# Moving and reshaping the hash products of a bucketed attention kernel

## What was changed

The host hands in q and k of each head once more as one 128-row array (q in rows 0 to 63, k in 64 to 127). It is loaded by a DMA of its own into a part of `x_sb` that is free in those heads. The hash is four products with a 128x32 weight of `proj` on its diagonal blocks. They run in block 0, behind the first half of the value product, where eight products stood in block 4. VectorE takes the bits in block 1 (192 columns where there were 384), GpSimd scales them ahead of its splits, and eight DMAs place them at the end of the head, once its last scores are made. The first two heads keep the old hash. `pair_sum` moves from the constants to a late load.

```diff
@@ sync
-            def place_bits(n, r):
+            def load_pair(n):
+                sp.dma_start(pair_qk, hash_dram[bass.ds(n, 1), :, :].rearrange("a p s -> p (a s)")).then_inc(pair_in, DMA)
...
+            def place_bits(n, r, m):
                 sp.wait_ge(bits_scaled, n)
+                sp.wait_ge(scores_ready, m * TILES + TILES)
                 for j in range(NQ):
-                    sp.dma_start((stack_a2, stack_b2)[j % 2][r][D:D + QUAD, (j // 2) * HC:(j // 2 + 1) * HC].bitcast(F32),
-                                 bits[j * QUAD:(j + 1) * QUAD, :].bitcast(F32)).then_inc(bits_in[r], DMA)
+                    for w, stack in enumerate((stack_a2, stack_b2)):
+                        at = j * QUAD + w * (QUAD // 2)
+                        sp.dma_start(stack[r][D:D + QUAD // 2, j * QT:(j + 1) * QT].bitcast(F32),
+                                     bits[at:at + QUAD // 2, 0:QT].bitcast(F32)).then_inc(bits_in[r], DMA)
...
             def body(m, r, k):
-                if within(m, 1):
-                    place_bits(m + 1, 1 - r)
+                if isinstance(m, int) and m == 0:
+                    place_first_bits()
                 if within(m, 2) and (not isinstance(m, int) or m > 0):
-                    sp.wait_ge(hash_ready, m + 2)
                     sp.wait_ge(k_again, m + 2)
                     load_qk(m + 2, r, both)
+                if within(m, 3):
+                    sp.wait_ge(hash_ready, m + 3)
+                    load_pair(m + 3)
...
+                if within(m, 2):
+                    place_bits(m + 2, r, m)
@@ gpsimd
             def body(m, r, k):
+                if within(m, 2) and (not isinstance(m, int) or m > 0):
+                    pool.wait_ge(k_low, m + 2)
+                    pool.wait_ge(k_again, m + 2)
+                    scale_bits(m + 2, QT, pair_times)
...
                     low_q(m + 2, r, both)
-                    scale_bits(m + 2)
+                    if isinstance(m, int) and m == 0:
+                        scale_bits(m + 2, QT, pair_times)
+                    pool.wait_ge(q_low, m + 3)
                     pool.wait_ge(bits_scaled, m + 2)
                     low_k(m + 2, r, both)
@@ tensor
+            def pair_hashes():
+                for j in range(NQ):
+                    last = nc.tensor.matmul(pair_ps[j * QUAD:(j + 1) * QUAD, :], pair_w, pair_qk[:, j * QT:(j + 1) * QT],
+                                            start=True, stop=True)
+                last.then_inc(hash_ready, 1)
...
-                    hashing = p == TILES - 2 and within(m, 2)
-
-                    def hashes_can_run():
-                        if hashing:
-                            pe.wait_ge(qk_in[r], (k + 2) * 2 * DMA)
-                            pe.wait_ge(hash_taken, m + 2)
-                            if within(m, -1):
-                                pe.wait_ge(x_scaled, m)
-
-                    transpose_probs(m, p, hashes_can_run)
+                    transpose_probs(m, p)
                     if p == 0 and within(m, -1):
                         pe.wait_ge(v_in[1 - r], (k + r) * DMA)
                         pe.wait_ge(hash_taken, min(m + 2, HEADS) if isinstance(m, int) else m + 2)
                         times_v(m - 1, 1 - r, 0)
+                    if p == 0 and within(m, 2):
+                        pe.wait_ge(hash_taken, m + 2)
+                        pe.wait_ge(pair_in, (m + 1) * DMA)
+                        pair_hashes()
...
-                    if hashing:
-                        hashes(both)
-                    if p == TILES - 1 and within(m, -1) and not within(m, 2):
+                    if p == TILES - 1 and within(m, -1):
                         pe.wait_ge(x_scaled, m)
@@ vector
+            def take_pair_hashes():
+                nc.vector.tensor_scalar(bits[:, 0:QT], pair_ps, 0.0, pair_less, ALU.is_gt, ALU.subtract)\
+                    .then_inc(hash_taken, 1)
...
-                    if p == TILES - 2 and within(m, 2):
+                    if p == (TILES - 2 if isinstance(m, int) and m == 0 else 1) and within(m, 2):
                         dve.wait_ge(hash_ready, m + 3)
-                        dve.wait_ge(bits_in[1 - r], (k + 1) * NQ * DMA)
-                        take_hashes()
+                        dve.wait_ge(bits_in[1 - r], placed(1 - r, k))
+                        take_pair_hashes()
```

More of the change, by code:

```diff
@@ L34, with kernel_program @@
 DMA = 16
-def kernel_program(nc, qk, v, consts, phi, w1, w2, w_in, w_out, out):
+def kernel_program(nc, qk, v, hash_in, late, consts, phi, w1, w2, w_in, w_out, out):
     B, H, _, _, S = qk.shape
@@ L64, in kernel_program @@
     v_dram = v.rearrange("b h p n -> (b h) p n")
+    hash_dram = hash_in.rearrange("b h p s -> (b h) p s")
     with ExitStack() as ctx:
@@ L88, in kernel_program @@
         proj_w = const[:, P + SL:P + SL + QUAD]
-        q_scale, k_scale, bit_less, bit_times = [const[:, P + SL + QUAD + c:P + SL + QUAD + c + 1] for c in range(4)]
-        pair_sum = const[:, P + SL + QUAD + 4:P + SL + QUAD + 4 + 2 * SL]
+        q_scale, k_scale, bit_less, bit_times, pair_less, pair_times = [
+            const[:, P + SL + QUAD + c:P + SL + QUAD + c + 1] for c in range(6)]
+        pair_w = const[:, P + SL + QUAD + 6:P + SL + QUAD + 6 + QUAD]
         ones = sb("ones", [P, P])
@@ L127, in kernel_program @@
         x_flat = x_sb[:, :, :, :].rearrange("p n t f -> p (n t f)")
+        pair_qk = x_sb[:, PAIRS - 1, :, :].rearrange("p t f -> p (t f)")
         SLOTS = 12
@@ L162, in kernel_program @@
         phi_sb = small[:, 0:CH * SL].rearrange("p (c s) -> p c s", c=CH)
+        pair_sum = small[:, HC // 2:HC // 2 + 2 * SL]
         d_high = small[:, 0:SL]
@@ L189, in kernel_program @@
         hash_ps = ps[:, 6:8, 0:HC // 2]
+        QT = S // NQ
+        pair_ps = ps[:, 7, 0:QT]
         ones_set = sem("ones_set")
@@ L209, in kernel_program @@
         late_bits = sem("late_bits")
+        pair_in = sem("pair_in")
         bits_in = [sem(f"bits_in{r}") for r in range(2)]
@@ L302, in place, with placed @@
             return HALF * r + p if p < HALF else HALF + p
+        def placed(r, k):
+            return k * 2 * NQ * DMA + (NQ if r else 2 * NQ) * DMA
         def target(m, r, k, p):
@@ L439, in load_v, with place_first_bits @@
                              v_dram[bass.ds(n, 1), :, :].rearrange("a p n -> p (a n)")).then_inc(v_in[r], DMA)
-            def place_bits(n, r):
+            def load_pair(n):
+                sp.dma_start(pair_qk, hash_dram[bass.ds(n, 1), :, :].rearrange("a p s -> p (a s)")).then_inc(pair_in, DMA)
+            def place_first_bits():
+                sp.wait_ge(bits_scaled, 1)
+                for j in range(NQ):
+                    sp.dma_start((stack_a2, stack_b2)[j % 2][1][D:D + QUAD, (j // 2) * HC:(j // 2 + 1) * HC].bitcast(F32),
+                                 bits[j * QUAD:(j + 1) * QUAD, :].bitcast(F32)).then_inc(bits_in[1], DMA)
+            def place_bits(n, r, m):
                 sp.wait_ge(bits_scaled, n)
+                sp.wait_ge(scores_ready, m * TILES + TILES)
                 for j in range(NQ):
-                    sp.dma_start((stack_a2, stack_b2)[j % 2][r][D:D + QUAD, (j // 2) * HC:(j // 2 + 1) * HC].bitcast(F32),
-                                 bits[j * QUAD:(j + 1) * QUAD, :].bitcast(F32)).then_inc(bits_in[r], DMA)
+                    for w, stack in enumerate((stack_a2, stack_b2)):
+                        at = j * QUAD + w * (QUAD // 2)
+                        sp.dma_start(stack[r][D:D + QUAD // 2, j * QT:(j + 1) * QT].bitcast(F32),
+                                     bits[at:at + QUAD // 2, 0:QT].bitcast(F32)).then_inc(bits_in[r], DMA)
             w1_halves = w1.rearrange("e (h c p) n -> p (e h) c n", p=P, h=2)
@@ L460, in _ @@
             load_qk(1, 1, both_second)
+            load_pair(2)
             sp.wait_ge(hash_ready, 1)
@@ L488, in body @@
                 elif isinstance(m, int) and m == HEADS - 1:
-                    sp.wait_ge(bits_in[1], PAIRS * NQ * DMA)
+                    sp.wait_ge(bits_in[1], placed(1, PAIRS - 1))
                     sp.dma_start(phi_sb, phi.rearrange("(c p) s -> p c s", p=P)).then_inc(phi_in, DMA)
+                    sp.dma_start(pair_sum, late).then_inc(phi_in, DMA)
                     sp.wait_ge(scores_ready, HEADS * TILES)
@@ L538, in low_k, with scale_bits @@
                     .then_inc(k_low, 1)
-            def scale_bits(n):
+            def scale_bits(n, cols, times):
                 pool.wait_ge(hash_taken, n + 1)
-                nc.gpsimd.tensor_tensor(bits[:, :], bits[:, :], bit_times.broadcast_to([P, HC]), ALU.mult)\
+                nc.gpsimd.tensor_tensor(bits[:, 0:cols], bits[:, 0:cols], times.broadcast_to([P, cols]), ALU.mult)\
                     .then_inc(bits_scaled, 1)
@@ L559, in _ @@
             pool.wait_ge(k_low, 2)
-            scale_bits(1)
+            scale_bits(1, HC, bit_times)
             pool.wait_ge(bits_scaled, 1)
@@ L612, in scores, with transpose_probs @@
```

(25 more changed lines are left out.)

## What the kernel has to compute

```python
# q, k, v: (2, 8, 768, 64), proj: (64, 6)
q_bits = (np.einsum('bhsd,dk->bhsk', q, proj) > 0)
k_bits = (np.einsum('bhsd,dk->bhsk', k, proj) > 0)
q_bucket = np.sum(q_bits * powers, axis=-1)
k_bucket = np.sum(k_bits * powers, axis=-1)
mask = q_bucket[:, :, :, None] == k_bucket[:, :, None, :]
scores = scale * np.matmul(q, k.transpose(0, 1, 3, 2))
scores = np.where(mask, scores, -1000000000.0)
attn = softmax(scores)
x = attn @ v
x = _moe_ref(x, phi, w1, w2)      # soft mixture of 8 experts
out = _moe2_ref(x, w_in, w_out)   # gated network, 512 to 2048 to 512
```

## Baseline

| | before |
|---|---|
| median of three runs | 439.01 us |
| the profiled execution, its own time | 438.68 us |
| its span | 436.9 us |
| TensorE matmuls busy | 430.2 us (98%) |
| VectorE busy | 276.3 us (63%) |
| ScalarE busy | 239.6 us (55%) |
| GpSimd busy | 132.0 us (30%) |
| granted TensorE clock, mean | 1.0 |

### Its profile

The page is one execution under the profiler, slowest core; times in us unless marked ns, Lnnn a source line. Parts: engine busy times, 40 slices in busy tenths (PEclk is TensorE's granted clock), DMA queues, the critical chain, the costliest instruction groups (busy, mean ns, idle before and its releaser), DMA issues.

```text
span 436.9 us, 8327 instructions
## 1 busy us (share of the span) xinstructions
PE 430.2 (98%) x3011; PEld 320.3 (73%) x3011; DVE 276.3 (63%) x608; ACT 239.6 (55%) x480; POOL 132.0 (30%) x102
## 2 busy tenths in 40 slices
PE   8999999999999999999999999999999999999996
PEld 7777687686776877777776754468888888888885
DVE  3868776677767776676753611068986856656661
ACT  5877877778777787787864411158732321132121
POOL 2858655586556865568000000000000000000000
PEclk9999999999999999999999999999999999999999
DMA  4564554445535455356519499991000200020002
GB/s 174 172 223 136 193 195 126 168 136 191 195 117 177 132 191 200 113 178 233 190 35 331 173 360 400 401 394 58 2 1 0 98 0 2 0 96 2 0 2 96
DMA packets 28041, 64.31 MB, mean 147 GB/s; under 512 B 2928, under 2 KB 7024, under 8 KB 28016
## 3 DMA queue, kind: packets, MB, share of 16 engines
q1 hardware_dynamic: 27728, 63.38, 41.6%
q10 hardware_dynamic: 288, 0.59, 0.4%
HBM read 57.87 MB, written 3.15 MB: 140 GB/s over the span
## 4 chain that ended last, share of the span: by engine, by line
PE 93%; DVE 2%; ACT 2%; DMA 1%; issue 0%; SPq 0%; ACTq 0%; DVEq 0%
PE ps L610 17%; PE ps L632 15%; PE ps L622 13%; PE ps L902 10%; PE ps L904 10%; PE ps L903 10%; PE ps L790 3%; PE ps L811 3%; PE ps L879 3%; PE ps L600 2%; DVE low_raw L1072 1%; DMA arena<-in_qk 1%; ACT arena L929 1%; PE ps L641 1%; PE ps L675 1%; PE ps L866 1%
## 5 line engine op out<-in xcount | busy, mean ns | idle before, releaser
L1072 DVE TENSOR_REDUCE low_raw<-ps 128x1 f32<-128x768 f32 x96 | 91.6, 954 | 58.5 <-PE ps L610 58.1
L929 ACT ACTIVATE arena<-ps,exp_bias,exp_scale 128x768 f32<-128x768 f32 x96 | 95.3, 993 | 12.9 <-DVE exp_scale L1075 9.6
L610 PE MATMUL ps<-stack_b,stack_a 96*128 96x384 f32 (+1 forms) x384 | 92.0, 361 | 1.6 <-ACT arena L929 1.2
L923 ACT COPY arena<-ps 128x384 f32<-128x384 f32 x144 | 63.9, 478 | 33.9 <-PE ps L622 33.9
L610 PEld LDWEIGHTS ps<-stack_b,stack_a 96*128 96x128 f32 (+1 forms) x384 | 62.4, 189 | 25.8 <-ACT arena L929 23.7
L622 PE MATMUL ps<-const,arena 128*128 128x128 f32 x576 | 78.9, 272 | 0.4 <-ACT arena L923 0.3
L902 PE MATMUL ps<-w_high,g_high 128*128 128x512 f32 x192 | 74.8, 390 | 0.0
L904 PE MATMUL ps<-w_high,g_low 128*128 128x512 f32 x192 | 74.7, 389 | 0.0
L903 PE MATMUL ps<-w_low,g_high 128*128 128x512 f32 x192 | 74.7, 389 | 0.0
L622 PEld LDWEIGHTS ps<-const,arena 128*128 128x128 f32 x576 | 68.7, 140 | 4.4 <-ACT arena L929 0.5
L1041 ACT ACTIVATE arena<-ps 128x512 f32<-128x512 f32 x48 | 28.5, 599 | 75.0 <-PE ps L879 74.9
(11 more groups left out here) (120 smaller groups left out, 412.1 us busy)
## 6 DMA issues: line engine op xcount, KB each, us to landing
ring_lo<-in_moe_w SPq DMA_DIRECT2D x6, 2048.0 KB, 11.7
ring_lo<-in_moe_w SPq DMA_DIRECT2D x12, 1024.0 KB, 5.3
arena<-in_qk SPq DMA_DIRECT2D x31, 384.0 KB, 3.5
arena<-in_moe_w SPq DMA_DIRECT2D x3, 2048.0 KB, 8.5
ring_lo<-in_moe_w_in SPq DMA_DIRECT2D x2, 1536.0 KB, 15.3
out<-ring_lo SPq DMA_DIRECT2D x12, 256.0 KB, 2.1
arena<-in_v SPq DMA_DIRECT2D x15, 192.0 KB, 2.4
x_sb<-in_moe_w SPq DMA_DIRECT2D x2, 1024.0 KB, 6.3
```

Of the source, the lines that this page charges most:

```text
L610: last = nc.tensor.matmul(s_ps[p % 2][:, c, :], a[r][0:used, rows], b[r][0:used, cols], start=(a is stack_a1), stop=(a is stack_a2))
L923: nc.scalar.copy(probs_t[:, place(r, p), b * HALF:(b + 1) * HALF, :], ring[b].rearrange("p (a s) -> p a s", a=HALF)).then_inc(t_taken[b], 1)
L929: nc.scalar.activation(probs[:, p % 2, :].rearrange("p (c s) -> p c s", c=2), s_ps[p % 2], ACT.Exp, bias=exp_bias[:, r, p:p + 1], scale=ex ...
L1072: nc.vector.tensor_reduce(low, s_ps[p % 2], axis=AX.XY, op=ALU.min).then_inc(min_found, 1)
```

## Expected

TensorE was taken to bound the heads, except one stretch in each where scores, minimum, exponential, next scores is longer. 439.0 + 14 x 0.38 (5.3) = 444.3 us; predicted 444.2, range 441.2 to 446.8.

## On the chip

The kernel now needs 1.4% more time.

| | before | after |
|---|---|---|
| median | 439.06 us | 445.19 us (444.85 to 445.61) |
| ratio | | 1.014, 95% interval 1.0128 to 1.0152 |
| the profiled execution, its own time | 438.68 us | 444.85 us |
| its span | 436.9 us | 443.1 us |
| granted TensorE clock, mean | 1.0 | 0.999 |

The forecast was 444.2 us (its sum comes to 444.3), in a range of 441.2 to 446.8. The change costs 6.13 us.

A forecast was written before the change was run, and what follows sets the result against it.

The forecast's parts named there:

- Leaving block 4 gains nothing: Block 4 to block 0: minimum and exponential set the 3.42 us, the 0.56 us hash fits inside; removal gains about nothing.
- Entering block 0 costs the whole group: Behind block 0's value product TensorE is full, so the hash adds 0.3 to 0.5 us a head, likeliest 0.38.
- Half the instructions, the same time: Four 128x32 products still stream 192 columns in four column groups, taking nearly as long as the old 0.56 us group.
- Fourteen heads: The added hash cost is paid in 14 heads: 14 x 0.38 = 5.3 us.
- The rest of the change off the path: VectorE's halved extraction, GpSimd's scaling, eight smaller placements and the extra load per head sit in idle time.
- The strongest way to the other side: Hash delayed last block's minimum and copies; 14 x 0.2 us less, about 436.2 us; faster by over 0.2%: chance 0.09.

## Review

### Why the prediction was right, and which of its terms were off

**The main cause.** The change takes the hash products of a head out of a stretch where TensorE, once they are gone, waits for the exponential instead. It puts four in their place, in block 0, where TensorE has no wait that they could fill. Behind the first half of the value product TensorE works without a gap until the next scores, and a group of products there delays them by 0.47 us. In 13 heads that is 6.1 us of the 6.53 us that the heads lost. The change costs 6.13 us in all. The proof is the kernel in which the products alone were moved from block 0 to block 4, with the extraction, the scaling, the extra load and the eight placements left as the change has them: it took 439.70 us against 445.19 us, and 13.79 us a head against 14.27, where the kernel before has 13.77.

**Leaving block 4 gains nothing: right.** The prediction read that the distance from the scores of block 4 to those of block 0 is set by VectorE's minimum and ScalarE's exponential. It was 3.42 us with the hash inside and is 3.43 without. TensorE's wait for the exponential took its place. The distance stayed 3.43 us when the products were put into block 4 again. How much fits was not foreseen: TensorE's own two blocks take 2.78 us, which leaves 0.65, and one group of 0.46 us with its seam of 0.18, by which a group starts later behind full-width transposes than scores do, fills that. With each product in block 4 made twice the distance grew by 0.28 us, for 0.32 us of products. So before the change TensorE's own work and the loop of the other engines were equally long there; the prediction had taken the loop for the longer one.

**Entering block 0 costs the whole group: right, its size too small.** The prediction took 0.38 us a head, the group less some overlap at the seams. The seams give nothing back: the group delays the scores by 0.47 us, and the head grew by 0.50. The trace of the kernel before had the better measure, the distance from the start of the old group to the scores behind it, 118.13 - 117.64 = 0.49 us:

```profile
117.64 0.56 PE L600 MATMUL ps<-arena,const 64*32 64x192 f32 x16
118.13 0.97 PE L610 MATMUL ps<-stack_b,stack_a 128*128 128x384 f32 x4
```

The products made twice in block 0 added 0.32 us a head, and, with what came once in the first two heads, 4.90 us in all (450.09 us). Cut to 8 columns they still delayed the scores by 0.18 us (441.74 us), a part that does not shrink with the columns and that the estimate left out. The Trainium skill, page "TensorEngine Tiling (Array Packing)", section Key Properties, says that a change of tiling mode drains TensorE. That the 8-column group still costs 0.18 us, and that a group behind full-width transposes starts 0.18 us later than scores do, agrees with it, though no run separates a drain from the weight loads and the issue of eight small instructions. From the value product into the group, a change of tile too, nothing is seen: it starts 2.08 us after the value product, as scores do, whose tile differs from the value product's too.

**Half the instructions, the same time: right.** Eight products of 64 rows left records of 0.56 us in all and four of 128 rows leave 0.53. They run side by side over the same 192 columns: one record of either kind takes 0.34 or 0.35 us, where one after the other four or eight of them would take far longer than the whole group did. The distance to the next scores went from 0.48 or 0.49 us to 0.46 or 0.47. The Trainium skill, page "TensorE: Matmul & The Clock Gate", section Measured speedup vs the span model, puts the span of packed products at the duration of one plus about 4 ns for each further tile. By that the four products saved would be worth some 16 ns, an estimate by that page; the trace, with 20 to 30 ns read from rows rounded to 10, agrees in size.

**Fourteen heads: wrong by one.** The prediction multiplied by 14. Moving the hash costs nothing in head 0, which has no value product and where TensorE waits for the exponential (by 0.39 and 0.33 us in two blocks): the kernel was 0.38 us ahead at the first scores of that head (12.19 against 12.57) and 0.39 ahead at its end. So it is 13 heads x 0.50 us = 6.5 us, less 0.39 us from the start, 6.1 us; the prediction had 14 x 0.38 = 5.3. Its price of a head was a quarter too low; the head too many and the start that it left out, 0.4 us each, took back half of that, and this part is luck. The gain at the start was not foreseen. The constants, loaded first, have 30 columns fewer of 260, which may be why, but no run tested it.

**The rest of the change off the path: right.** With the products cut to 8 columns, all else in place, a head took 0.20 us more than before, and 0.18 of it lies between those products and the scores. With the products alone in block 4 the steady head took 0.02 us more. That kernel is still 0.85 us over the one before, most of it in its first two heads: head 0 makes a second hash there, and in head 1 TensorE waits 0.54 us for the load.

**The strongest way to the other side** was that the hash in block 4 had been delaying the last block's minimum and copies, and that its time would come back, while the new products hid under the value product. The unchanged 3.43 us and the 0.47 us behind the value product rule both out.

**What went against an expectation.** When extraction and scaling were moved back along with the products, the kernel took 455.85 us, slower than either. The early scaling is no ornament of the change: with it late, eight placements at 0.63 us each held up the next load of q and k, and the circle of placing, loading, splitting and scaling took 15.2 us in the mean, where a head of the kernel before takes 13.77.

### What to carry to other kernels

Price work on the busiest engine by the stretch it stands in. Measure that stretch from start to start of the same operation, and compare it with the loop of the other engines that runs across it: work inside such a loop is free up to the difference, and where the engine never waits it is paid in full. When work is moved, the gain at the old place and the cost at the new one are two separate questions, and fewer instructions answer neither. And count slack with the seams: a group of another tile shape can take more room than its own length, here 0.64 us for 0.46.

### What the runs showed that was not expected

- A group of small products has a price apart from its columns: 0.18 us for 8 columns, 0.47 for 192, 0.79 for twice 192.
- Behind the value product, tiles of 64 columns, the group started at once, 2.08 us after it, which is when the scores would have started. Behind full-width transposes it started 0.18 us later than scores would, 0.75 us against 0.57. The value product, of another tile too, also starts 0.75 us after them (107.52 to 108.27 in the kernel with the products alone in block 4).
- Smaller placements are not quicker to issue. SyncE issues one of 16 rows every 0.63 us, and the kernel before issued its placements of 32 rows every 0.57 to 0.64 us. So eight take 5 us of a head, and they delay every load that stands behind them on that queue.
